# Attention, a routed expert layer and an MLP on one core: the second expert's weight loads move between the row gathers, and spare products are added ahead of the first slots

## Chip, cores and metric

One core of a Trainium2 chip runs one program. The metric is the device time of an execution in microseconds (us); the table below has the runs of the kernel before and the execution that the profiler recorded.

## What is computed

Three layers follow each other. All data is float32.

```python
# x: (8, 8, 512, 64), state: (8, 8, 32, 64)
a = softmax(x @ state.T / 8);   xread = a @ state          # each token reads the state
a2 = softmax(state @ x.T / 8);  sread = a2 @ x             # each state row reads the tokens
x = concatenate([xread, sread], axis=2)                    # to 4608 rows of 512

logits = normalize(x) @ normalize(expert_emb).T / tau      # 8 experts
e = argmax(logits); gate = softmax(logits)[e]
x = gate * (relu(x @ w1[e]) @ w2[e])                       # w1[e]: 512 x 1024, w2[e]: 1024 x 512

h = x @ w_in                                               # 512 x 2048
out = (h * clip(h + 3, 0, 6) / 6) @ w_out                  # 2048 x 512
```

## The kernel before, in words

All engines run side by side and wait for each other by semaphores that are written out by hand; the order of the work on each engine is the order of the code.

**Attention stage.** 16 groups g = 2b + q: batch b, heads 4q to 4q+3. For a group TensorE makes the scores (`scores`, lines 513 and 519), turns them (`turn_scores`, `turn_weights`, lines 541, 527 and 533) and makes both reads (`reads`, lines 550 and 554); line 550's last product raises the semaphore `pe_xr`, once per group. SyncE loads the inputs of a group and stores the rows of x to `x_rows` in device memory (lines 290 to 341). On VectorE, `rows_out` and `state_rows` follow each `pe_xr`. `state_rows` sums the heads' shares of the logits: a reduction alone for q = 0 (line 1053), for q = 1 a reduction (1055) and an addition of 128x32 elements (`lg + lgs`, line 1058). Behind it in VectorE's order stand two small steps and four products (line 1068) that free PSUM bank 3, for which TensorE's line 527 waits.

**Expert weights.** Each set of weights is 8 chunks of 128x1024 (512 KB), four of w1 and four of w2. GpSimd splits each chunk into a high and a low part: a cast (`tensor_copy`, lines 404 and 438) and a subtraction of two tensors in SBUF (`lo_part`, line 397), which raises `w_ready`. Two slots of SBUF hold two sets. Sets 0 and 1 (the first two experts) are loaded by GpSimd's own queue during the attention stage (`load_early`, line 422): 16 chunks, through the two buffers of `raw`, chunk n + 1 after `pe_xr` has reached n + 2, and from chunk 13 on through the first buffer alone, each load after the split ahead of it. The second buffer is then free for `r_x`, the last 256 rows of x, which SyncE loads behind a wait for `w_ready` at 12 (line 331). Sets 2 to 9 are loaded by SyncE behind all stores of gathered rows (line 348) and split by GpSimd in `split_set` (line 408), each after the last slot of the expert whose place it takes.

**Routing.** About 30 dependent steps of VectorE (lines 1102 to 1174) with a few products of TensorE (lines 588 to 618) sort the tokens by expert. The tokens of each expert fill whole slots of 128 rows; there are 41 slots. `slot_token` (line 1156) tells which row of x goes where, and the two tables that TensorE reads come shortly behind it (`tables_made`).

**Gathers.** GpSimd gathers the rows of each slot from `x_rows` (line 451): slots 0 and 1 into `xs`, the others through a ring of four buffers to `x_slots` in device memory (SyncE, line 346), from where ScalarE's queue loads them two slots ahead (`load_rows`, line 883). A gather waits for the store that frees its buffer. After the 41 gathers GpSimd scatters 34 tiles of token words (line 457), reads them back (line 460), and goes on to `split_set(2, ...)`.

**Slots.** For each slot TensorE turns x (`turn_x`, line 634), makes 24 products with w1 (`first_products`, line 646), turns the hidden rows (`turn_hidden`, line 670) and makes 24 products with w2 (`second_products`, line 677). ScalarE and VectorE split each turned operand (lines 902 and 1180, 909 and 1191). The first two slots are written out ahead of the loop (lines 695 to 700). The MLP follows (lines 748 to 799).

Of the kernel before, what the change touches and what calls it, by code (L numbers as in the profile page):

```python
# [35 lines left out]
B, H, S, NS, D = 8, 8, 512, 32, 64  # L36
DM = H * D
KD = DM // P
# [6 lines left out]
SLOT_TILES = TILES + E - 1  # L45
# [8 lines left out]
RAW = 1024  # L54
RING = 4
CHUNKS = KD + KE // 2
BOTH = 12
SETS = E + HALF
SCALE = 1.0 / float(np.sqrt(D))
WORK = 10146  # L60
# [9 lines left out]
def program(nc, xT_in, x_in, st_in, stT_in, embT_in, tau_in, w1_in, w2_in, win_in, wout_in, out):  # L70
# [5 lines left out]
    with ExitStack() as ctx:  # L76
# [207 lines left out]
        def load_raw(eng, n_set, c, buffer, loaded):  # L284
            src, two = raw_chunk(n_set, c)
            if two:
                buffer = buffer.rearrange("p (k n) -> p k n", k=2)
            eng.dma_start(buffer, src).then_inc(loaded, 16)

        @block.sync  # L290
        def _(sp):
            sp.dma_start(embT[:], embT_in.rearrange("(k p) e -> p k e", p=P)).then_inc(emb_in, 16)
            sp.dma_start(tau[:], tau_in.to_broadcast((P, 1))).then_inc(emb_in, 16)

            def store(b, q):

                g = 2 * b + q
                sp.wait_ge(xq_copied, g + 1)
                sp.dma_start(x_rows_b[b][:, :, q * QC:(q + 1) * QC] if isinstance(b, int) else
                             x_rows_b[bass.ds(b, 1), :, :, q * QC:(q + 1) * QC].rearrange("a p t c -> (a p) t c"),  # L300
                             xq[q]).then_inc(x_stored[q], 16)
                sp.wait_ge(sr_copied, 4 * (g + 1))
                dst = s_rows_b[b] if isinstance(b, int) else s_rows_b[bass.ds(b, 1)].rearrange("a h s d -> (a h) s d")
                sp.dma_start(dst[q * HQ:(q + 1) * HQ], sr[q]).then_inc(x_stored[q], 16)

            def group(b, q, earlier):
                g = 2 * b + q

                wait_count(sp, pe_se, g - 1)
                src = xT_in[bass.ds(b, 1), 2 * q:2 * q + 2].rearrange("a k p s -> (a p) k s")  # L310
                sp.dma_start(xT[q], src).then_inc(a_loaded[q], 16)
                sp.dma_start(stT[q], stT_in[bass.ds(b, 1), q:q + 1].rearrange("a c p k s -> (a c p) k s"))\
                  .then_inc(a_loaded[q], 16)
                wait_count(sp, pe_sr, g - 1)
                sp.dma_start(xtok[q], x_in_b[bass.ds(b, 1), :, :, q * QC:(q + 1) * QC].rearrange("a p t c -> (a p) t c"))\
                  .then_inc(b_loaded[q], 16)
                sp.dma_start(bd[q][:, 0:QO], st_in[bass.ds(b, 1), q:q + 1].rearrange("a c p n -> (a c p) n"))\
                  .then_inc(b_loaded[q], 16)
                if earlier:
                    store(b - 1, q)  # L320

            for q in range(2):
                group(0, q, False)
            with sp.Fori(1, B) as b:
                for q in range(2):
                    group(b, q, True)


            for q in range(2):
                sp.wait_ge(x_stored[q], 2 * 16 * (B - 1))  # L330
            sp.wait_ge(w_ready, BOTH)
            last = P - NS
            sp.dma_start(r_x[:, 0], x_rows[XTILES * P:(XTILES + 1) * P, :]).then_inc(st_earlier, 16)
            sp.dma_start(r_x[0:last, 1], x_rows[(XTILES + 1) * P:(XTILES + 1) * P + last, :]).then_inc(st_last, 16)
            for q in range(2):

                sp.wait_ge(sr_copied, 4 * (2 * B - 1 + q))
                for h in range(HQ):
                    c0 = q * QC + h * D
                    sp.dma_start(r_x[last:P, 1, c0:c0 + D], sr[q][h * NS:(h + 1) * NS, :]).then_inc(st_last, 16)  # L340
                store(B - 1, q)

            for j in range(2, SLOT_TILES):
                first = 0 if j % 4 >= 2 else 1
                sp.wait_ge(gathered[j % 4], 16 * (j // 4 + 1 - first))
                sp.dma_start(x_slots[j * P:(j + 1) * P, :], gat[j % 4]).then_inc(slots_stored[j % 4], 16)

            for n_set in range(2, SETS):
                for c in range(CHUNKS):
                    sp.wait_ge(w_ready, n_set * CHUNKS + c + 1 - (RING if n_set > 2 or c >= RING else c + 1))  # L350
                    load_raw(sp, n_set, c, raw_ring[c % RING], raw_loaded[c % RING])

        @block.gpsimd
        def _(pool):
# [61 lines left out]
                pool.wait_ge(w2_free, n_set - 1)  # L416
                split_part(n_set, slot, range(KD, CHUNKS))

            def early_buffer(n):
                return n % 2 if n < BOTH else 0  # L420

            def load_early(n):
                pool.wait_ge(pe_xr, min(n + 1, 2 * B))
                earlier = [k for k in range(n) if early_buffer(k) == early_buffer(n)]
                if earlier:
                    pool.wait_ge(w_ready, earlier[-1] + 1)
                load_raw(pool, n // CHUNKS, n % CHUNKS, raw_ring[early_buffer(n)], raw_early[early_buffer(n)])

            load_early(0)
            for n in range(2 * CHUNKS):  # L430
                if n < BOTH:
                    load_early(n + 1)
                slot, c = n // CHUNKS, n % CHUNKS
                whole = raw_ring[early_buffer(n)]
                uses = len([k for k in range(n + 1) if early_buffer(k) == early_buffer(n)])
                pool.wait_ge(raw_early[early_buffer(n)], 16 * uses)
                at = slot * WSLOT + c * RAW + (W1H if c < KD else W2H - KD * RAW)
                pool.tensor_copy(W[:, at:at + RAW], whole).then_inc(hi_made, 1)
                pool.wait_ge(hi_made, n + 1)
                lo_part(slot, c, whole)  # L440
                if BOTH <= n < 2 * CHUNKS - 1:
                    load_early(n + 1)

            pool.wait_ge(tokens_listed, 1)
            for q in range(2):
                pool.wait_ge(x_stored[q], 2 * 16 * B)
            for j in range(SLOT_TILES):
                first = 0 if j % 4 >= 2 else 1
                if j // 4 > first:
                    pool.wait_ge(slots_stored[j % 4], 16 * (j // 4 - first))  # L450
                pool.indirect_dma_start(xs[j] if j < 2 else gat[j % 4], None, x_rows,  # L451
                                        bass.IndirectOffsetOnAxis(ap=slot_token[:, j:j + 1], axis=0))\
                    .then_inc(xs_first[j] if j < 2 else gathered[j % 4], 16)

            pool.wait_ge(tokens_sorted, 1)
            for t in range(TILES):
# [49 lines left out]
        def _(pe):  # L506
# [166 lines left out]
            def second_products(j):  # L673
# [8 lines left out]
                for half in range(2):  # L682
# [8 lines left out]
                    if half == 1:  # L691
                        with pe.Else():
                            unused().then_inc(tiles_done, 1)

            pe.wait_ge(tables_made, 2)
            turn_x(0, 0)
            first_products(0)
            turn_x(1, 1)
            turn_hidden(0)
            first_products(1)  # L700

            def both(j, par):
# [612 lines left out]
```

## Time and profile before

| | us |
|---|---|
| median of 3 runs | 1459.33 |
| lowest and highest | 1457.16, 1460.54 |
| the profiled execution's own time | 1456.15 |
| span in its profile | 1454.4 |
| TensorE busy | 1371.9 (94%) |
| VectorE, ScalarE, GpSimd busy | 571.0 (39%), 313.3 (22%), 422.1 (29%) |
| mean granted TensorE clock | 0.979 |

In the profile TensorE is PE (its weight loads PEld), VectorE DVE, ScalarE ACT, GpSimd POOL and SyncE SP. Times of rows are counted from the start of the span. A row of the timeline has the start, the duration, the engine, the line of the kernel, the operation with output and inputs, and in brackets how long the engine was idle before and what ended it. A mean granted clock of 1.0 is 2.4 GHz, 0.5 is 1.2 GHz.

### The profile page before, as it was taken

Reading aid. Unit: us, or ns where it says so; the run is one execution under the profiler, and the core shown is the slowest. Engines: PE = TensorE matmul, PEld = TensorE weight load, DVE = VectorE, ACT = ScalarE, POOL = GpSimd, SP = SyncE. Lnnn points to the kernel's source line nnn. Section 1 sums busy time; section 2 is a strip of 40 time slices with the busy share of each in tenths; the row PEclk is TensorE's granted clock in tenths of the full one; section 3 lists DMA queues with packets and bytes.
Section 4 is the critical chain, followed back from the end, with each engine's and each line's share of the span. In section 5 each row is a group of like instructions: output and inputs, shape, how many; then the busy total and the mean of one; then the engine's idle time right before and its main releaser. Section 6 shows DMA issues by size and latency. Waiting matters only on the chain. (4 is left out here: it accounts for less than half of the span.)

```text
span 1454.4 us, 19882 instructions
## 1 busy us (share of the span) xinstructions
PE 1371.9 (94%) x6421; PEld 1120.4 (77%) x6422; DVE 571.0 (39%) x1005; ACT 313.3 (22%) x643; POOL 422.1 (29%) x348
## 2 busy tenths in 40 slices
PE   7888479999999999997999999999999999999996
PEld 5566358888888888885888878888788887888886
DVE  6777522222222222225444444344444444443443
ACT  4555312222222222223111111111111111111111
POOL 2445244653488351767202020020200202001010
PEclk9999779999999999998999999999999999999999
DMA  6778278822355332534101010010100101001000
GB/s 217 251 259 256 88 212 284 249 46 101 102 175 184 111 114 87 178 130 140 29 0 59 1 58 0 0 58 0 58 0 0 58 0 58 0 2 42 1 29 15
DMA packets 71964, 132.67 MB, mean 91 GB/s; under 512 B 10528, under 2 KB 31072, under 8 KB 71936
## 3 DMA queue, kind: packets, MB, share of 16 engines
q1 hardware_dynamic: 48208, 74.25, 15.3%
q0 software_dynamic: 12208, 37.08, 8.3%
q10 hardware_dynamic: 11520, 20.98, 4.7%
q8 instruction: 17, 0.28, 0.1%
q14 instruction: 11, 0.09, 0.0%
HBM read 93.36 MB, written 38.85 MB: 91 GB/s over the span
## 5 line engine op out<-in xcount | busy, mean ns | idle before, releaser
L774 PE MATMUL PS<-weights,operands 128*128 128x512 f32 x1632 | 397.0, 392 | 2.8 <-DVE operands L1226 2.8
L760 PE MATMUL PS<-operands,weights 128*128 128x512 f32 (+1 forms) x1728 | 395.5, 379 | 0.0
L760 PEld LDWEIGHTS PS<-operands,weights 128*128 128x128 f32 x1728 | 315.2, 189 | 61.5
L774 PEld LDWEIGHTS PS<-weights,operands 128*128 128x128 f32 x1632 | 303.6, 188 | 68.3 <-DVE operands L1226 3.6
L478 POOL DMA_INDIRECT out<-work,sorted_words x34 | 33.4, 983 | 678.1 <-ACT work L967 670.4
L961 ACT ACTIVATE operands<-work 128x512 fp32r<-128x512 f32 (+1 forms) x144 | 87.7, 609 | 635.4 <-DVE work L1220 635.4
L646 PE MATMUL PS<-weights,operands 128*128 x888 | 216.1, 400 | 3.3 <-DVE operands L1180 3.3
L1218 DVE TENSOR_SCALAR work<-PS 128x512 f32<-128x512 f32 (+1 forms) x144 | 95.3, 662 | 314.2 <-PE PS L760 314.2
L677 PE MATMUL PS<-weights,operands 128*128 x888 | 212.1, 395 | 0.9 <-DVE operands L1191 0.9
L646 PEld LDWEIGHTS PS<-weights,operands 128*128 128x128 f32 x888 | 166.8, 191 | 38.3 <-issue 3.9
L677 PEld LDWEIGHTS PS<-weights,operands 128*128 128x128 f32 x888 | 164.0, 188 | 34.4 <-issue 1.2
L1226 DVE TENSOR_TENSOR operands<-work,operands 128x512 fp32r<-128x512 f32 (+1 forms) x144 | 97.0, 674 | 103.8 <-ACT operands L961 103.8
L397 POOL TENSOR_TENSOR weights<-raw_weights,weights 128x1024 fp32r<-128x1024 f32 x48 | 114.1, 2376 | 3.9
L1180 DVE TENSOR_TENSOR operands<-PS,operands 128x512 fp32r<-128x512 f32 x41 | 28.4, 692 | 219.2 <-ACT operands L902 219.2
L1220 DVE SCALAR_TENSOR_TENSOR work<-work,PS 128x512 f32<-128x512 f32 (+1 forms) x144 | 94.8, 658 | 4.9
L896 ACT ACTIVATE work<-PS 128x512 f32<-128x512 f32 x82 | 44.6, 598 | 186.0 <-PE PS L646 186.0
L909 ACT ACTIVATE operands<-PS 128x512 fp32r<-128x512 f32 x82 | 44.7, 597 | 180.3 <-PE PS L670 174.0
L1186 DVE COPY work<-PS 128x512 f32<-128x512 f32 x41 | 28.3, 691 | 134.2 <-PE PS L677 133.6
L404 POOL CAST weights<-raw_weights 128x1024 fp32r<-128x1024 f32 x32 | 34.2, 1070 | 149.7 <-POOLq L411 119.0
L397 POOL TENSOR_TENSOR weights<-work,weights 128x1024 fp32r<-128x1024 f32 x32 | 64.2, 2008 | 2.6
L1191 DVE TENSOR_TENSOR operands<-PS,operands 128x512 fp32r<-128x512 f32 x82 | 52.9, 686 | 17.1 <-ACT operands L909 17.1
L451 POOL DMA_INDIRECT work<-x_rows,slot_token x41 | 39.1, 954 | 70.0 <-DMA x_slots<-work 43.4
(160 smaller groups left out, 892.2 us busy)
## 6 DMA issues: line engine op xcount, KB each, us to landing
raw_weights<-in_w SPq DMA_DIRECT2D x24, 512.0 KB, 3.4
work<-in_w SPq DMA_DIRECT2D x24, 512.0 KB, 3.4
y_slots<-work ACTq DMA_DIRECT2D x41, 256.0 KB, 2.2
x_slots<-work SPq DMA_DIRECT2D x39, 256.0 KB, 4.0
work<-x_slots ACTq DMA_DIRECT2D x39, 256.0 KB, 2.8
work<-in_xT SPq DMA_DIRECT2D x16, 512.0 KB, 4.1
work<-in_x SPq DMA_DIRECT2D x16, 512.0 KB, 4.8
raw_weights<-in_w POOLq DMA_DIRECT2D x16, 512.0 KB, 3.8
```

The source lines that it names most:

```text
L397: pool.tensor_tensor(W[:, at + lo:at + lo + RAW], whole, f32(W[:, at + hi:at + hi + RAW]), ALU.subtract).then_inc(w_ready, 1)
L646: return pe.matmul(PS[:, 1 + n, :], x[:, k], W[:, bass.ds(off + (w + k * FE + n * 512), 512)], start=(k == 0 and x is xTh and w == W1H), s ...
L677: return pe.matmul(PS[:, 5, :], h[:, k], W[:, bass.ds(off + (w + k * DM), 512)], start=(k == 0 and h is hTh and w == W2H), stop=(k == KE - ...
L760: mm = pe.matmul(PS[:, up_bank(s, f), 0:n], W[:, c0:c0 + P], y[k][:, 0:n], start=(k == 0 and y is yTh and w == W1H), stop=(k == KD - 1 and ...
L774: mm = pe.matmul(PS[:, 4 + t, :], g[f % 2][:, t * P:(t + 1) * P], W[:, c0:c0 + DM], start=(f == 0 and g is gh and w == W2H), stop=(f == 15 ...
L896: act.activation(hid[:, n * 512:(n + 1) * 512], PS[:, 1 + n, :], ACT.Relu).then_inc(relu_done, 1)
L909: act.activation(ops[:, 1024 + n * 512:1536 + n * 512], PS[:, 3 + n, :], ACT.Copy)\
L961: act.activation(gh[f % 2][:, 0:n], hact[f % 2][:, 0:n], ACT.Copy).then_inc(gh_made, 1)
L1191: dve.tensor_tensor(ops[:, 2048 + n * 512:2560 + n * 512], PS[:, 3 + n, :], f32(ops[:, 1024 + n * 512:1536 + n * 512]), ALU.subtract)\
L1218: dve.tensor_scalar(clip[f % 2][:, 0:n], h, 3.0, 0.0, ALU.add, ALU.max).then_inc(clip_done, 1)
L1220: dve.scalar_tensor_tensor(out=hact[f % 2][:, 0:n], in0=clip[f % 2][:, 0:n], scalar=6.0, in1=h, op0=ALU.min, op1=ALU.mult).then_inc(act_do ...
L1226: dve.tensor_tensor(gl[f % 2][:, 0:n], hact[f % 2][:, 0:n], f32(gh[f % 2][:, 0:n]), ALU.subtract)\
```

## The change

Sets 0 and 1 are no longer loaded alike. Set 0's eight chunks are loaded and split in the attention stage, chunk n + 1 after `pe_xr` has reached 2n + 1, chunk 0 without a wait. SyncE's wait goes from 12 to 8. Set 1's first two loads are issued behind the gather of slot 5; then each of the next eight gathers is followed by a split of set 1 and the issue of the load two chunks on. The other gathers follow. On TensorE 18 products of 128x256 in bfloat16 that nothing reads run ahead of the wait for the tables, 8 between the first slot's turn and its products, and 16 ahead of the second slot's products.

```diff
--- before.py
+++ after.py
@@ -54,7 +54,6 @@
 RAW = 1024
 RING = 4
 CHUNKS = KD + KE // 2
-BOTH = 12
 SETS = E + HALF
 SCALE = 1.0 / float(np.sqrt(D))
 WORK = 10146
@@ -328,7 +327,7 @@
 
             for q in range(2):
                 sp.wait_ge(x_stored[q], 2 * 16 * (B - 1))
-            sp.wait_ge(w_ready, BOTH)
+            sp.wait_ge(w_ready, CHUNKS)
             last = P - NS
             sp.dma_start(r_x[:, 0], x_rows[XTILES * P:(XTILES + 1) * P, :]).then_inc(st_earlier, 16)
             sp.dma_start(r_x[0:last, 1], x_rows[(XTILES + 1) * P:(XTILES + 1) * P + last, :]).then_inc(st_last, 16)
@@ -416,41 +415,50 @@
                 pool.wait_ge(w2_free, n_set - 1)
                 split_part(n_set, slot, range(KD, CHUNKS))
 
-            def early_buffer(n):
-                return n % 2 if n < BOTH else 0
-
             def load_early(n):
-                pool.wait_ge(pe_xr, min(n + 1, 2 * B))
-                earlier = [k for k in range(n) if early_buffer(k) == early_buffer(n)]
-                if earlier:
-                    pool.wait_ge(w_ready, earlier[-1] + 1)
-                load_raw(pool, n // CHUNKS, n % CHUNKS, raw_ring[early_buffer(n)], raw_early[early_buffer(n)])
+                load_raw(pool, n // CHUNKS, n % CHUNKS, raw_ring[n % 2], raw_early[n % 2])
+
+            def split_early(n):
+                slot, c = n // CHUNKS, n % CHUNKS
+                pool.wait_ge(raw_early[n % 2], 16 * (n // 2 + 1))
+                at = slot * WSLOT + c * RAW + (W1H if c < KD else W2H - KD * RAW)
+                pool.tensor_copy(W[:, at:at + RAW], raw_ring[n % 2]).then_inc(hi_made, 1)
+                pool.wait_ge(hi_made, n + 1)
+                lo_part(slot, c, raw_ring[n % 2])
 
             load_early(0)
-            for n in range(2 * CHUNKS):
-                if n < BOTH:
+            for n in range(CHUNKS):
+                if n + 1 < CHUNKS:
+                    pool.wait_ge(pe_xr, 2 * n + 1)
+                    wait_count(pool, w_ready, n)
                     load_early(n + 1)
-                slot, c = n // CHUNKS, n % CHUNKS
-                whole = raw_ring[early_buffer(n)]
-                uses = len([k for k in range(n + 1) if early_buffer(k) == early_buffer(n)])
-                pool.wait_ge(raw_early[early_buffer(n)], 16 * uses)
-                at = slot * WSLOT + c * RAW + (W1H if c < KD else W2H - KD * RAW)
-                pool.tensor_copy(W[:, at:at + RAW], whole).then_inc(hi_made, 1)
-                pool.wait_ge(hi_made, n + 1)
-                lo_part(slot, c, whole)
-                if BOTH <= n < 2 * CHUNKS - 1:
-                    load_early(n + 1)
+                split_early(n)
 
             pool.wait_ge(tokens_listed, 1)
             for q in range(2):
                 pool.wait_ge(x_stored[q], 2 * 16 * B)
-            for j in range(SLOT_TILES):
+
+            def gather_x(j):
                 first = 0 if j % 4 >= 2 else 1
                 if j // 4 > first:
                     pool.wait_ge(slots_stored[j % 4], 16 * (j // 4 - first))
                 pool.indirect_dma_start(xs[j] if j < 2 else gat[j % 4], None, x_rows,
                                         bass.IndirectOffsetOnAxis(ap=slot_token[:, j:j + 1], axis=0))\
                     .then_inc(xs_first[j] if j < 2 else gathered[j % 4], 16)
+
+            ahead = 6
+            for j in range(ahead):
+                gather_x(j)
+            for n in range(2):
+                load_early(CHUNKS + n)
+            for n in range(CHUNKS):
+                gather_x(ahead + n)
+                split_early(CHUNKS + n)
+                if n + 2 < CHUNKS:
+                    pool.wait_ge(w_ready, CHUNKS + n + 1)
+                    load_early(CHUNKS + n + 2)
+            for j in range(ahead + CHUNKS, SLOT_TILES):
+                gather_x(j)
 
             pool.wait_ge(tokens_sorted, 1)
             for t in range(TILES):
@@ -692,11 +700,20 @@
                         with pe.Else():
                             unused().then_inc(tiles_done, 1)
 
+            def spare(count):
+
+                for _ in range(count):
+                    pe.matmul(PS[:, 7, 0:256], ones_bf[:], counts_mask[:, 0].rearrange("p t e -> p (t e)")[:, 0:256],
+                              start=True, stop=True)
+
+            spare(18)
             pe.wait_ge(tables_made, 2)
             turn_x(0, 0)
+            spare(8)
             first_products(0)
             turn_x(1, 1)
             turn_hidden(0)
+            spare(16)
             first_products(1)
 
             def both(j, par):
```

## Rows read from the trace of the kernel before

**Rows 1.** The page's 40 slices of the span: TensorE's busy tenths and granted clock.

```profile
PE   7888479999999999997999999999999999999996
PEclk9999779999999999998999999999999999999999
```

**Rows 2.** Stretches between GpSimd's load issues, L1058 alone: length, VectorE busy, clock, DMA share, GB/s.

```profile
26.40:36.46 10.06, 2.01 (x1) 1.00 0.90 274
...
45.43:56.70 11.27, 1.88 (x1) 0.85 0.69 224
...
120.66:130.72 10.06, 1.88 (x1) 1.00 0.82 267
130.72:139.08 8.36, 0.00 (x0) 1.00 0.75 243
139.08:147.45 8.37, 0.19 (x1) 1.00 0.82 254
```

**Rows 3.** Timeline of all engines, 47 to 52 us.

```profile
47.15 2.35 POOL L397 TENSOR_TENSOR weights<-raw_weights,weights 128x1024 fp32r<-128x1024 f32 x1
...
47.66 1.88 DVE L1058 TENSOR_TENSOR logits<-logits,work 128x32 f32 x1 [0.16 <-DVE work L1055]
...
51.11 0.72 PE L527 MATMUL PS<-ident,work 128*128 128x128 f32 x4 [1.76 <-DVE work L1068]
```

**Rows 4.** Timeline of all engines, 141 to 144 us.

```profile
141.30 0.19 DVE L1058 TENSOR_TENSOR logits<-logits,work 128x32 f32 x1 [0.15 <-DVE work L1055]
...
142.79 1.03 POOL L438 CAST weights<-raw_weights 128x1024 fp32r<-128x1024 f32 x1 [2.98 <-DMA raw_weights<-in_w]
...
143.06 0.66 PE L527 MATMUL PS<-ident,work 128*128 128x128 f32 x4
```

**Rows 5.** Timeline of TensorE from the routing's end to the first slots, and a later slot.

```profile
184.68 1.34 PE L618 MATMUL PS<-work 128*128 128x82 bf16 x17 [0.99 <-DVE work L1151]
190.49 1.09 PE L634 MATMUL PS<-ident,work 128*128 128x128 f32 x4 [4.47 <-DMA work<-x_rows,slot_token]
193.52 7.98 PE L646 MATMUL PS<-weights,operands 128*128 x24 [1.94 <-DVE operands L1180]
...
204.65 7.31 PE L646 MATMUL PS<-weights,operands 128*128 x24 [1.31 <-DVE operands L1180]
...
230.78 5.74 PE L646 MATMUL PS<-weights,operands 128*128 x24
```

**Rows 6.** Stretches of half a microsecond: PE, PEld, DVE, ACT, POOL busy, PEclk, DMA share, GB/s.

```profile
198.00:198.50 0.50, 0.50 (x3) 0.41 (x2) 0.00 (x0) 0.00 (x0) 0.00 (x0) 0.65 1.05 385
...
205.00:205.50 0.50, 0.50 (x3) 0.45 (x2) 0.04 (x1) 0.00 (x0) 0.00 (x0) 0.67 1.26 250
...
208.50:209.00 0.50, 0.50 (x3) 0.38 (x3) 0.00 (x0) 0.00 (x0) 0.45 (x1) 0.91 0.90 348
```

**Rows 7.** Timeline of TensorE in the attention stage: waits at L513 and L527.

```profile
29.14 1.98 PE L513 MATMUL PS<-work 128*128 128x512 f32 x4 [1.33 <-DMA work<-in_stateT]
...
68.03 1.99 PE L513 MATMUL PS<-work 128*128 128x512 f32 x4 [1.54 <-DMA work<-in_stateT]
...
140.88 1.98 PE L513 MATMUL PS<-work 128*128 128x512 f32 x4 [0.37 <-DMA work<-in_stateT]
...
151.37 0.63 PE L527 MATMUL PS<-ident,work 128*128 128x128 f32 x4 [2.49 <-DVE work L1068]
```

**Rows 8.** Waits of TensorE, 0 to 164 us: us in total, times, longest.

```profile
PE PS L513 <- DMA work<-in_stateT: 7.3, 9, 1.5
```

**Rows 9.** Timeline of GpSimd: last gather, first split of set 2, of set 3.

```profile
271.71 0.94 POOL L451 DMA_INDIRECT work<-x_rows,slot_token  x1 [2.77 <-DMA x_slots<-work]
...
347.40 1.03 POOL L404 CAST weights<-raw_weights 128x1024 fp32r<-128x1024 f32 x1 [23.16 <-POOLq L411]
...
396.57 1.04 POOL L404 CAST weights<-raw_weights 128x1024 fp32r<-128x1024 f32 x1 [17.88 <-POOLq L411]
```

**Rows 10.** A stretch of ten microseconds during the gathers, columns as in rows 6.

```profile
230.00:240.00 10.00, 10.00 (x51) 8.39 (x50) 2.67 (x4) 2.66 (x5) 3.77 (x4) 1.00 0.86 257
```

## The prediction

> **What bounds the kernel now.** I read the page first: TensorE is busy for 94% of the span, and nearly without a break from about 210 us on; its granted clock is low only in slices 5 and 6 of 40, besides single dips [rows 1]. So time can be won only ahead of 210 us: in the attention stage (to 156 us), in the routing (156 to 186 us, a chain of small VectorE steps that the diff leaves alone) and in the first slots. The chain of waits is of no use here, as it holds one DMA of under 1 us; I went by stretches instead.
>
> GpSimd takes a step in the attention stage each time a group's reads (pe_xr) are done, so its load issues mark the groups. Cut at these marks, the stage falls into two kinds of stretch [rows 2]. The plain ones last 8.36 us. The six that end in pe_xr 3, 5, 7, 9, 11 and 13 last 10.06, 11.27, 10.22, 10.22, 10.07 and 10.06, together 61.90 us. In each of these six VectorE's add of the logits (L1058, 32 elements a row) takes 1.88 to 2.04 us. The same add takes 0.19 us in the stretch from 139.08, and that stretch lasts 8.37. What differs is GpSimd: the add ends within 0.05 us of the end of GpSimd's subtraction L397 (47.66 + 1.88 = 49.54 against 47.15 + 2.35 = 49.50) [rows 3], while at 141.30 GpSimd has nothing to do until a load lands at 142.79 [rows 4]. VectorE is shut out while GpSimd subtracts. Behind the add stand, in VectorE's order, the two csum steps and the four products L1068; TensorE's transposes L527 wait for those (1.76 us in rows 3, no wait in rows 4). At 51.8 us the clock fell for some 3 us after this wait, which is why that one stretch has 11.27 us at a mean clock of 0.85 [rows 2].
>
> After the routing, TensorE waits 4.47 us for the first gather, does the first slot's 24 products in 7.98 us and the second's in 7.31, against 5.74 in the plain slots [rows 5]. The granted clock is 0.5 (1.2 GHz) until 198.3, full (2.4 GHz) to 205.2, 0.5 again to 208.5, then full [rows 6].
>
> **The change part by part.**
> *Splits in the attention stage.* There are 8 instead of 16, and load n+1 and split n now wait for pe_xr 2n+1, an odd count. L1058 runs only behind an even one, some 2.1 us after it; L397 runs from 1.7 to 4.1 us after its count. So of the six collisions none is left. The odd counts have had these splits all along, in stretches of 8.36 us, so they cost nothing there. The last split is an exception: load 7 is issued only at count 13, lands some 3.6 us later (as loads 13 to 15 do now), and L397 then runs from 5.4 to 7.8 us behind the count; the next L1058 is due at 8.4 + 2.1 = 10.5. No collision.
> The price of a stretch without it: 8.36, by the one at 139.08, would make 61.90 - 6 x 8.36 = 11.7 us. But in five of the six TensorE also waited 0.59 to 1.54 us for the transposed state to arrive (L513; 1.33 in the first, 1.54 the longest), against 0.37 in the control [rows 7]. Part of that lay beside VectorE's stall and comes to light now. If each wait w stays as it is, a stretch lasts 8.0 + w (8.37 with the control's 0.37); with 1.33, 0, 1.54, 0.59, 0.76 and 1.13 that makes 53.35, a gain of 8.5 us. If the waits vanish, because a 512 KB load per even count is gone, the stretches last 48.0: a gain of 13.9. I take w = 0.6, since the bytes per time stay the same (4.2 MB in 16.7 us for 4.7 MB in 18.4): 51.6 us, a **gain of 10.3 us**.
> *The stage's edges.* Load 0 now goes at about 13 us instead of 18.4; from 15 to 19 us the DMA engines stand idle, so 0. SyncE's wait falls from 12 to 8 splits. Split 7 ends 7.8 us behind count 13, while the two loads behind that wait also need the stores of batch 6, which land some 9 us behind count 14: 0. The splits 13 to 15 that leave the tail have stood beside nothing that VectorE needed: 0.
> *Spare products.* There are 18, 8 and 16 of 256 columns in bfloat16. The nearest row is the product of 512 columns: 5.74/24 = 0.239 us at the full clock and, from the first slot, some 0.43 at the low one; half of each gives 0.12 and 0.21. The 18 start at 186.0 behind the last L618, last 3.8 us at the low clock and end at 189.9, ahead of the gather's landing at 190.49: no cost. The clock came back after 4.8 us of unbroken work the first time and after 3.9 us the second [rows 5, 6]; with L618's last batch in front there are now 5.2 us of it from 184.68. I therefore expect the full clock by 190. That gives turn_x 0.60 for 1.09 (0.5 us gained), then the 8 spares (1.0 us) lie in the 1.9 us in which ScalarE and VectorE split x, and the 24 products take 5.74 for 7.98 (2.24 gained). The 16 take 1.9 us in a gap of 1.31 (0.5 lost with what overlaps), and the second 24 take 5.74 for 7.31 (1.57 gained). Sum 0.5 + 2.24 - 0.5 + 1.57 = **3.8 us**. Bounds: if no spare raises the clock, the 16 last 3.4 us and I lose 2.1; with everything kept and the 16 hidden, 4.3.
> Whether the clock holds over the transposes is the open point. The trace has a gap of 2.5 us (148.87 to 151.37) with no fall, and one of 1.76 (49.35 to 51.11) with one, so gaps decide nothing by length alone [rows 3, 7]. The Trainium skill, TensorE: Matmul & The Clock Gate, Part 4: PE-mode transpose, says that transposes don't count as work for the gate; the same page (What's actually happening) says that the moment of the rise differs from run to run. By that rule 7 us with mere transposes and spares could leave the first 24 products low, and the sum would be near the lower bound just given.
> *Eight loads and splits between gathers.* Gathers 0 to 5 keep their times. Two loads of 512 KB follow at 194.4 + 0.6, then eight rounds of one gather (0.94 + 0.30), one split (1.05 + 0.08 + 2.35) and one load issue (0.75): 5.5 us each, 44 us, where the same eight gathers took 17. GpSimd so ends its gathers some 26 us later than 272.6 [rows 9]. Nobody needs them sooner: slot 6 is turned at about 261 and each later one 12.3 us on, against one gather per 5.5 us. Then come 34 scatters, the reload, and the split of set 2, which waited 23.16 us for expert 0's last slot; it starts some 3 to 7 us late. TensorE first needs set 2 some 6 us after expert 1's last products at 396.57; its first half, split from 347.40 on in 13 us, was ready by 360.4; and ahead of set 3 GpSimd stands idle for another 17.88 us (set 3's first split is the row at 396.57) [rows 9]. Cost 0; if that cover were gone, each microsecond would be one. The 16th split is also awaited by SyncE's loads of set 2, which stand behind the last store of a gather (about 300) anyway.
> *Contention.* Between 195 and 235 us the DMA engines are busy at 0.86 to 0.91 (the least is 230 to 240) [rows 10], and 4.2 MB come on top. The first 1 MB (3.5 us at 300 GB/s) falls on the load of slot 2, issued at 196.74, and on the store of slot 3. Slot 2's rows landed by about 201.3 (4.6 us) and are needed at 211.8 - 3.8 = 208.0: room for 6.7 us. Nothing else is needed sooner. Cost 0; upper bound 2 us.
>
> **Sum.** 10.3 + 3.8 = 14.1 us off the profiled run's own 1456.15 us: 1442.0. The median of the runs shown is 1459.33, 3.2 us over the profiled one, so on their level **1445.2 us**. The sum's own range is 1441 to 1449 (8.5 to 13.9, and 2 to 4.3).
>
> **Rivals.**
> 1. *The clock doesn't hold* (no spare helps, or it falls in the gap ahead of the first 24 products). For it: the fall at 51.8 and the rule above. Against: 5.2 us of unbroken work. 10.3 - 2.1 = 8.2 at worst: 1451.
> 2. *Arrivals take the stall's place*: L513 waits longer as TensorE arrives sooner. For it: 7.3 us of such waits [rows 8] and a DMA share of 0.8 in the stage. Against: the control, with the same traffic, waited 0.37. If two thirds of the gain go, 3.5 + 3.8: 1452 to 1454.
> 3. *The change doesn't do what it says in the attention stage*: the slow add isn't GpSimd's doing. Against: six ends that agree within 0.05 us. 3.8 us alone: 1455.5.
> 4. *Slower: GpSimd becomes late with set 2.* Place: between the last gather and split set 2, if loads interleaved with gathers wait for each other. It decides from the point where GpSimd is 23 + 42 = 65 us later than now instead of 26, a round of 10 us instead of 5.5; rounds of 13 us would make it 87 late, 22 too many, less the 14 gained: 1467. Against: loads now land 3.6 to 4.2 us after their issue.
>
> **How the numbers follow.** Forecast 0.62, rival 1 0.15, rival 2 0.11, rival 3 0.05, rival 4 0.05, and 0.02 for no case. The range leaves out rivals 3 and 4, a third of rival 2 and some of the tails: 1441 to 1453.5. A measurement of this kernel can tell 0.2%, 2.9 us, from no change; all of the forecast and of rival 1 and most of 2 and 3 are beyond it. So faster 0.88, same 0.07, slower 0.05.
>
> **What would show it.** L1058 at 0.19 us eight times, and the stretches between counts all at 8.0 to 9 us; TensorE's wait at L527 for VectorE gone in every second group, the one at L513 not above 1 us in the mean; the routing 30 us as before; granted clock 1.0 from ahead of the first slot's products on, and both first sets of 24 at 5.74; slot 2 turned with no wait; GpSimd's wait ahead of set 2 near 0 and TensorE without a wait there. The prediction is wrong if L1058 stays long, if L513's waits grow by more than a microsecond each, if the clock falls between the first two slots, or if TensorE waits for weights or rows after 210 us.

## The result and the profile after

The changed kernel takes 1446.45 us (median of 5 runs, 1444.58 to 1449.16) against 1459.33 before: a ratio of 0.9918, 95% interval 0.990 to 0.9936, or 12.9 us less. The profiled execution took 1444.58 us with a span of 1442.8, 11.6 us under the span before.

The page's two lines answer to [rows 1]. Where the clock was at 7 tenths in two slices, it is now at 5 in one, and TensorE is at 9 tenths of busy time in the sixth slice instead of 7; the second slice and the nineteenth rose by one tenth, and the others are as before:

```profile
PE   7988499999999999998999999999999999999996
...
PEclk9999599999999999998999999999999999999999
```

The next view has stretches of the attention stage with VectorE's addition alone (its line is now 1075; length, VectorE busy, clock, DMA share, GB/s). I cut them at VectorE's first step behind each count, because GpSimd no longer marks them all. The first six are the ones with the addition that follow the even counts 2 to 12; the last two end at counts 15 and 16. They answer to [rows 2].

```profile
25.85:35.38 9.53, 0.19 (x1) 1.00 0.78 254
43.70:52.16 8.46, 0.19 (x1) 1.00 0.72 236
60.46:68.90 8.44, 0.19 (x1) 1.00 0.80 253
77.19:86.15 8.96, 0.19 (x1) 1.00 0.82 273
94.43:103.41 8.98, 0.19 (x1) 1.00 0.81 275
111.70:120.43 8.73, 0.19 (x1) 1.00 0.78 251
...
128.72:137.43 8.71, 0.19 (x1) 1.00 0.63 203
137.43:147.25 9.82, 0.00 (x0) 0.83 0.33 105
```

The addition is short everywhere. None of the six is down to the plain 8.3, and the very last stretch took 9.82 us, at a clock of 0.83, where it had 8.30 before. The timeline of all engines in one of the six shows what is left, where [rows 3] had a wait of 1.76 us at the transposes:

```profile
96.92 0.19 DVE L1075 TENSOR_TENSOR logits<-logits,work 128x32 f32 x1 [0.15 <-DVE work L1072]
...
97.06 1.98 PE L521 MATMUL PS<-work 128*128 128x512 f32 x4 [0.93 <-DMA work<-in_stateT]
...
99.24 0.63 PE L535 MATMUL PS<-ident,work 128*128 128x128 f32 x4
```

TensorE's transposes (now line 535) wait for nobody; the scores ahead of them wait 0.93 us for the transposed state. The last stretch, in TensorE's timeline, has the same gap of 2.49 us as [rows 7], but here the clock fell after it, and the reads took 3.73 us for 2.21:

```profile
141.54 0.63 PE L535 MATMUL PS<-ident,work 128*128 128x128 f32 x4 [2.49 <-DVE work L1085]
142.00 0.60 PE L541 MATMUL PS<-ident,work 128*128 128x128 f32 x4
143.39 3.73 PE L558 MATMUL PS<-work 128*128 128x292 f32 x8 [0.79 <-issue]
```

TensorE from the routing's end, which answers to [rows 5]:

```profile
176.37 1.34 PE L626 MATMUL PS<-work 128*128 128x82 bf16 x17 [0.99 <-DVE work L1168]
177.51 3.64 PE L706 MATMUL PS<-counts_mask,ones_bf 128*128 128x256 bf16 x18
182.14 0.63 PE L642 MATMUL PS<-ident,work 128*128 128x128 f32 x4 [0.98 <-DMA work<-x_rows,slot_token]
182.60 1.04 PE L706 MATMUL PS<-counts_mask,ones_bf 128*128 128x256 bf16 x8
184.71 5.75 PE L654 MATMUL PS<-weights,operands 128*128 x24 [1.07 <-DVE operands L1197]
190.30 0.60 PE L642 MATMUL PS<-ident,work 128*128 128x128 f32 x4
191.15 1.15 PE L678 MATMUL PS<-ident,work 128*128 128x128 f32 x8 [0.25 <-ACT work L913]
192.13 1.91 PE L706 MATMUL PS<-counts_mask,ones_bf 128*128 128x256 bf16 x16
193.80 5.70 PE L654 MATMUL PS<-weights,operands 128*128 x24
```

The 18 spares end 0.98 us ahead of the gather's rows, the first turn is already fast, and both sets of 24 take 5.7 us. The granted clock, in half microseconds as in [rows 6], rose 4.2 us into this unbroken work, and stayed up:

```profile
179.00:179.50 0.50, 0.50 (x4) 0.37 (x3) 0.47 (x2) 0.00 (x0) 0.50 (x1) 0.50 0.00 0
180.50:181.00 0.50, 0.50 (x5) 0.34 (x3) 0.45 (x2) 0.00 (x0) 0.50 (x1) 0.89 1.11 270
...
181.50:182.00 0.50, 0.00 (x0) 0.00 (x0) 0.16 (x1) 0.00 (x0) 0.50 (x1) 1.00 0.69 98
```

GpSimd's timeline, answering to [rows 9], has the last gather, the reload behind the scatters, and the first split of set 2 with no idle time ahead of it:

```profile
292.29 0.94 POOL L445 DMA_INDIRECT work<-x_rows,slot_token  x1 [0.55 <-DMA x_slots<-work]
...
343.58 1.82 POOL L468 DMA_DIRECT2D sorted_words<-by_expert  x1 [7.05 <-issue]
345.40 1.06 POOL L403 CAST weights<-raw_weights 128x1024 fp32r<-128x1024 f32 x1
```

It starts some 10 us later than expert 0's last slot would allow (347.40 - 12.5 = 334.9), and TensorE has no wait for weights or rows behind 200 us.

**Where the time went.** This table is worked out from the profiles, for the two kernels and all experiments (us). "First" is the time of count 1; "six" the stretches behind the even counts 2 to 12; "seven" the plain ones up to count 14; "last two" those up to 16; "routing" ends with the token list; "slots" goes from there to the turn of slot 2; "rest" to the end of the span. "Falls" are the stretches of low granted clock between 20 us and the routing's own low one. The six of the kernel before are 62.4 us by this cut, and 61.90 by the cut of the prediction.

| kernel | first | six | seven | last two | routing | slots | rest | falls |
|---|---|---|---|---|---|---|---|---|
| before | 18.1 | 62.4 | 58.3 | 16.8 | 30.8 | 25.5 | 1242.6 | at 51 |
| changed | 17.8 | 53.1 | 57.8 | 18.5 | 30.8 | 21.3 | 1243.5 | at 143 |
| changed, again | 20.6 | 52.7 | 58.2 | 19.7 | 30.8 | 21.4 | 1243.4 | at 146 |
| moved, no spares | 18.1 | 55.2 | 57.8 | 17.4 | 30.8 | 23.7 | 1244.4 | none |
| spares only | 17.8 | 62.6 | 58.1 | 18.7 | 30.8 | 21.3 | 1243.7 | at 30, 153 |
| subtraction behind addition | 20.2 | 52.9 | 58.9 | 20.1 | 30.8 | 24.4 | 1243.5 | at 145 |
| even counts | 20.0 | 63.6 | 58.3 | 21.8 | 30.8 | 21.4 | 1243.3 | at 52, 73, 148, 158 |
| two loads only | 17.9 | 54.4 | 57.8 | 19.1 | 30.7 | 22.2 | 1244.3 | at 30, 143 |
| state store later | 18.3 | 52.4 | 58.0 | 17.0 | 30.8 | 21.4 | 1243.4 | none |
| spares in gap | 18.0 | 53.4 | 57.8 | 17.8 | 30.8 | 21.5 | 1244.4 | none |
| both of these | 20.5 | 53.6 | 57.8 | 17.2 | 30.8 | 21.5 | 1244.4 | none |
| without the 18 | 17.9 | 53.8 | 58.1 | 17.6 | 30.8 | 22.7 | 1243.5 | none |
| without the 16 | 20.2 | 52.1 | 57.8 | 18.8 | 30.8 | 21.1 | 1244.3 | at 145 |
| all gathers first | 18.2 | 57.1 | 57.8 | 19.3 | 30.8 | 21.5 | 1243.4 | at 31, 147 |

Between the two profiled executions the six gave 9.3 us, the edges ahead of count 14 0.8, the last two took back 1.8 (the fall at 143), the first slots gave 4.15, and the rest took 0.9. The rest goes in part with the clock, which is low for some time between 645 and 685 us in each trace: the five traces with 20.5 us of it have 1244.3 or 1244.4, the other experiments and the changed kernel, with 10.2 to 17.1 us, 1243.3 to 1243.7. The 1242.6 of the kernel before stands alone, and why is open.

### The profile page after: what moved, and what is told of

Read it like the earlier page. It is cut to its first block and busy times, and to the rows that moved or that the text cites. A ratio compares the mean times of both kernels' runs of the same rounds, so it can differ in the third digit from the quotient of the medians.

```text
span 1442.8 us, 19958 instructions
## 1 busy us (share of the span) xinstructions
PE 1372.7 (95%) x6463; PEld 1120.7 (78%) x6464; DVE 560.2 (39%) x1005; ACT 313.4 (22%) x643; POOL 422.6 (29%) x348
## 5 line engine op out<-in xcount | busy, mean ns | idle before, releaser
L1208 DVE TENSOR_TENSOR operands<-PS,operands 128x512 fp32r<-128x512 f32 x82 | 52.9, 686 | 17.6 <-ACT operands L926 17.5
```

Of the source, the lines that this page charges most:

```text
L1208: dve.tensor_tensor(ops[:, 2048 + n * 512:2560 + n * 512], PS[:, 3 + n, :], f32(ops[:, 1024 + n * 512:1536 + n * 512]), ALU.subtract)\
```

## The experiments

The times are medians; the ratio is to the kernel before, run beside them on the same chip. The experiments ran in three groups, and the kernel before had medians of 1457.58, 1457.52 and 1457.82 us there.

**The moved loads without the spares.** All three calls of `spare` are taken out.

```diff
-            spare(18)
             pe.wait_ge(tables_made, 2)
             turn_x(0, 0)
-            spare(8)
             first_products(0)
...
             turn_hidden(0)
-            spare(16)
```

> The changed kernel without its 42 spare products; the moved loads stay. Theory (two independent gains, about 8.3 us ahead of the routing's end and 4.15 us in the first slots): 8 to 9 us below the kernel before, so 1450 to 1451.5, and 3.5 to 4.5 us above the changed kernel; in the trace both first sets of 24 products are long again (7.3 to 8 us) and the attention stage is as in the changed kernel. Rival (the loads themselves also change the first slots, or the spares gave less than their stretch shows): the distance to the changed kernel is under 2 us.

Measured: 1450.93 us, ratio 0.9956 (0.9942 to 0.9969), so 6.7 us below the kernel before, and above the changed kernel by 3.8 to 5.5 us, according to which of its two ratios is taken (0.993, measured again below, or 0.9918). The rival fell. The moved loads alone gave 6.7 us and the spares alone 2.4 (below), 9.1 together, against 10 to 13 for the whole change; the intervals allow two separate gains. But the trace missed two things that I expected: the six stretches took 55.2 us, with waits of 1.16 us in the mean for the transposed state, and the second set was not long without spares:

```profile
186.60 7.98 PE L654 MATMUL PS<-weights,operands 128*128 x24 [1.94 <-DVE operands L1194]
...
197.46 5.76 PE L654 MATMUL PS<-weights,operands 128*128 x24 [1.04 <-DVE operands L1194]
```

**The spares alone, in the kernel before.** The function `spare` and its three calls are added to the kernel before, nothing else.

```diff
+            spare(18)
             pe.wait_ge(tables_made, 2)
             turn_x(0, 0)
+            spare(8)
             first_products(0)
...
             turn_hidden(0)
+            spare(16)
```

> The kernel before with the 42 spare products alone. Theory: 3.5 to 4.5 us below the kernel before (1455 to 1456), the slow logits addition and the six long stretches unchanged, both first sets of 24 products at 5.7 us. Rival (the clock's rise depends on the place of its own phase, so the spares help in some runs only): the mean gain is about 2 us, and a set at 7 us or more is seen in this trace.

Measured: 1455.15 us, ratio 0.9985 (0.9976 to 0.9994): 2.4 us, less than expected, though both sets take 5.7 us in the trace. The reason is in the table: without all three spares the slots' part took 25.5, 23.7 and 24.4 us, and the profile of before, from which I had read the price, was the longest of these. With them it took 21.3 to 21.5 in eight traces. In the ninth, of the run with two loads only, the clock rose only at 187.6 us, inside the first set: the turn took 1.09 us and the set 5.95, and the part 22.2. The mean difference is 3.0 us. So the rival has a point as well: the spares do not bring the clock up in time in every execution.

**GpSimd's subtraction held back until the addition is done.** All 16 loads and splits stay in the attention stage.

```diff
                 pool.wait_ge(hi_made, n + 1)
+                if n % 2 == 0 and n < BOTH:
+                    pool.wait_ge(lg_added, n + 2)
                 lo_part(slot, c, whole)
```

> The kernel before, all 16 loads and splits in the attention stage, but GpSimd's subtraction of a chunk that is split behind an even count waits until VectorE's addition of the logits is done. Theory (VectorE is shut out by the subtraction): the addition takes 0.19 us everywhere and the attention stage is 8 to 10 us shorter although it carries the same transfers, 1449.5 to 1451.5. Rival (the gain comes from 8 loads fewer in the stage, or from less GpSimd work in it): under 3 us gained. TensorE's waits at the transposed state are as in the changed kernel, 0.8 us in the mean of the six, if the loads at even counts don't matter for them, and over 1.2 us if they do.

Measured: 1453.16 us, ratio 0.9963 (0.9951 to 0.9975). The trace gives the mechanism without any load moved. The order of the two is now the other way round, and the addition is short:

```profile
100.77 0.19 DVE L1060 TENSOR_TENSOR logits<-logits,work 128x32 f32 x1 [0.15 <-DVE work L1057]
...
101.12 2.35 POOL L397 TENSOR_TENSOR weights<-raw_weights,weights 128x1024 fp32r<-128x1024 f32 x1 [0.93 <-DVE logits L1060]
```

The six stretches have 52.9 us, as in the changed kernel (53.1 and 52.7). So GpSimd's subtraction is the cause of the 9.3 us, and the number of loads is not. TensorE waited 0.78 us in the mean of the six for the transposed state, as in the changed kernel (0.80) with half the loads, but here it waited at six other counts as well: 12 waits and 8.4 us in all. The whole kernel gained 4.4 us only, half of what I expected and not much above the rival's 3, so it is the trace and not the time that decides between them; in the profiled execution 3.3 us went in the last two stretches (fall at 145) and 2.1 us ahead of count 1. Whether these account for the medians as well is open.

**The changed kernel with its splits behind even counts.**

```diff
-                    pool.wait_ge(pe_xr, 2 * n + 1)
+                    pool.wait_ge(pe_xr, 2 * n + 2)
```

> The changed kernel, with load n+1 and split n behind count 2n+2 instead of 2n+1, so that seven subtractions meet the addition again; everything else as changed. Theory: six or seven additions of 1.9 to 2.0 us, and 8 to 10 us given back: 1454.5 to 1456.5. Rival (fewer loads in the stage are the gain): within 3 us of the changed kernel.

Measured: 1463.07 us, ratio 1.0036 (1.0023 to 1.005), slower even than the kernel before, with half the transfers in the stage and the spares in place. One of seven collisions, from the timeline:

```profile
106.89 2.35 POOL L396 TENSOR_TENSOR weights<-raw_weights,weights 128x1024 fp32r<-128x1024 f32 x1
107.24 2.06 DVE L1075 TENSOR_TENSOR logits<-logits,work 128x32 f32 x1 [0.15 <-DVE work L1072]
```

The six took 10.5 us more than in the changed kernel and the last two, with the seventh collision, 3.3 more. The direction is as the theory has it, the size (15 to 17 us by the ratios) more than the 8 to 10 that I had expected: I had priced the stalls alone, and the clock fell behind two of them (at 52 and 73 us) and twice in the last two stretches. Another 2.2 us between the two profiled executions lie ahead of count 1, where this edit changes nothing. Here the choice between an odd and an even count weighs more than the whole change gains.

**Only two of the eight weight loads in the attention stage.** Chunks 2 to 7 of the first expert's weights are left out, and their splits work on old data.

```diff
-                pool.wait_ge(raw_early[n % 2], 16 * (n // 2 + 1))
+                pool.wait_ge(raw_early[n % 2], 16 if n < CHUNKS else 16 * (n // 2 - 2))
...
-                    load_early(n + 1)
+                    if n + 1 < 2:
+                        load_early(n + 1)
```

> The changed kernel with only the first two of the attention stage's eight weight loads; the other six are left out, so that the splits stand but work on old data (it leaves out chunks 2 to 7 of the first expert's weights). It asks what TensorE's waits for the transposed state (0.80 us in the mean of the six groups of the changed kernel, where I had taken 0.6) come from. Theory (issue time and latency of SyncE's own transfers; the weight loads are over by then): the six stretches keep 52.5 to 53.5 us and the time stays within 1.5 us. Rival (the weight loads compete with the state's): the waits fall under 0.3 us and the six stretches under 50.5.

Measured: 1446.84 us, ratio 0.9917 (0.9902 to 0.9932). My theory fell: of TensorE's waits for the state (us in total, times, longest; from 21 to 150 us) one is left, in the first group, where the changed kernel has eight:

```profile
PE PS L522 <- DMA work<-in_stateT: 2.4, 1, 2.4
```

```profile
PE PS L521 <- DMA work<-in_stateT: 5.7, 8, 1.5
```

The later five of the six stretches all lie between 8.44 and 8.46 us, against 43.57 / 5 = 8.71 in the changed kernel. So the weight loads do delay the state, although each is issued some 8 us ahead of the count at which TensorE waits. The loads in between seem to hand the delay on: from issue to landing, the load of the transposed state took 4.4 us in the median in the changed kernel (26 to 130 us) and 3.6 without the weight loads (38 to 130 us), and behind count 5, where a weight load goes out just ahead of it, the load of x took 4.84 us instead of 3.56. The gain is smaller than the rival had it (under 50.5 us for the six), as TensorE then waits for VectorE's products:

```profile
100.87 0.66 PE L536 MATMUL PS<-ident,work 128*128 128x128 f32 x4 [0.48 <-DVE work L1086]
```

Without the weight loads the five stretches are 1.3 us shorter in all; the first one had a wait of 2.39 and a fall of the clock and took 12.1, which hid it in this execution.

**The state rows' store behind the next loads.** On SyncE the store that waits for VectorE's last products is put behind the next group's loads of xT and of the transposed state.

```diff
                  .then_inc(x_stored[q], 16)
-                sp.wait_ge(sr_copied, 4 * (g + 1))
-                dst = s_rows_b[b] if isinstance(b, int) else s_rows_b[bass.ds(b, 1)].rearrange("a h s d -> (a h) s d")
-                sp.dma_start(dst[q * HQ:(q + 1) * HQ], sr[q]).then_inc(x_stored[q], 16)
...
                   .then_inc(a_loaded[q], 16)
+                if pending is not None:
+                    store_state(*pending)
                 wait_count(sp, pe_sr, g - 1)
```

> The changed kernel; on SyncE the store of a group's state rows, which waits for VectorE, is issued behind the next group's first two loads instead of ahead of them. Theory of the remaining waits (the load of the transposed state is issued too late because that store stands ahead of it on SyncE): the waits of the six groups fall from 0.80 to under 0.3 us each and the time falls by 2.5 to 4.5 us, to 1442 to 1444. Rival (its latency grows under the other transfers wherever it is issued): waits above 0.6, time within 1.5 us.

Measured: 1445.73 us, ratio 0.9927 (0.9913 to 0.994), no difference to the changed kernel. The rival held: the loads go out earlier, take longer (6.4 us in the median from issue to landing, against 4.4) and arrive when they did. The six waits have 0.69 us in the mean:

```profile
PE PS L530 <- DMA work<-in_stateT: 5.4, 8, 0.9
```

**Spares in the gap ahead of the last group.**

```diff
+            pe.wait_ge(consts, 11 + chunk_rows)
+            for _ in range(18):
+                pe.matmul(PS[:, 0, 0:256], ones_bf[:], counts_mask[:, 0].rearrange("p t e -> p (t e)")[:, 0:256],
+                          start=True, stop=True)
             turn_weights(B - 1, 1)
             reads(B - 1, 1)
```

> The changed kernel with 18 more spare products (into a free bank) in the 2.5 us gap ahead of the last group's turned weights, the gap after which the clock fell in four of the six traces so far (1.3 to 2.8 us lost in the last two stretches) and didn't in two. Theory (idle TensorE lowers the clock there): no fall in the last two stretches, which then take 16.8 to 17.4 us, and the median is 0.5 to 2 us lower. Rival (the fall depends on something else than this gap): it is still there in the trace; no difference.

Measured: 1445.01 us, ratio 0.9916 (0.9902 to 0.9929). TensorE's timeline: the gap is down to 0.53 us and the reads behind it have their 2.21 back.

```profile
140.09 2.13 PE L590 MATMUL PS<-counts_mask,ones_bf 128*128 128x256 bf16 x18
142.75 0.63 PE L535 MATMUL PS<-ident,work 128*128 128x128 f32 x4 [0.53 <-DVE work L1089]
...
144.60 2.21 PE L558 MATMUL PS<-work 128*128 128x292 f32 x8 [0.79 <-issue]
```

The last two stretches took 17.8 us, above the 16.8 to 17.4 expected, since one of them had a longer wait for the state. The expectation counted falls in four of six traces; over all traces without these spares the clock fell there in 8 of 12, and in none of 2 with them. That fits, but two traces are few, and the median doesn't stand clear of the changed kernel's. Not settled.

**Both of these.** The two edits above in one kernel.

> Both of the two edits before: the state store behind the next loads and the 18 spares in the gap. If both theories hold, 3 to 6 us below the changed kernel: 1440.5 to 1443.5. If only one holds, that one's gain.

Measured: 1444.1 us, ratio 0.9912 (0.9898 to 0.9925). It is the lowest median of all, but its interval overlaps both of the changed kernel's; no faster version is shown.

**The changed kernel again**, unedited, for the three beside it.

> The changed kernel itself, unedited, on the same chip as the three beside it, so that they can be compared with it. 11 to 13.5 us below the kernel before.

Measured: 1447.54 us, ratio 0.993 (0.9916 to 0.9944), 10.3 us below the kernel before. Both measurements of the change together say 10 to 13 us. In this execution count 1 came at 20.6 us instead of 17.8.

**Without the 18 spares.**

```diff
-            spare(18)
             pe.wait_ge(tables_made, 2)
```

> The changed kernel without the 18 spares behind the routing (8 and 16 stay). Theory (the 18 raise the clock by the first turn, after 5 us of unbroken work): without them the first 24 products start at the low clock and take 7 us or more, and the time is 1.5 to 3 us higher. Rival (the 8 would do): first set at 6.3 us or less, time within 1 us.

Measured: 1448.74 us, ratio 0.9939 (0.9924 to 0.9954), 1.2 us above the changed kernel beside it, within the intervals. The trace lies between theory and rival. The 8 spares and the set itself raise the clock, part of the way into the set:

```profile
182.43 1.09 PE L642 MATMUL PS<-ident,work 128*128 128x128 f32 x4 [4.55 <-DMA work<-x_rows,slot_token]
183.31 1.91 PE L706 MATMUL PS<-counts_mask,ones_bf 128*128 128x256 bf16 x8
185.46 6.48 PE L654 MATMUL PS<-weights,operands 128*128 x24 [0.24 <-issue]
```

The slots' part is 22.7 us, against 21.4: the 18 are worth 1.3 us there in this trace, less than half of what all three give.

**Without the 16 spares.**

```diff
             turn_hidden(0)
-            spare(16)
             first_products(1)
```

> The changed kernel without the 16 spares ahead of the second slot. They cost 0.5 us by themselves (1.9 us of work in a gap of 1.3). Theory (the fall at 205 us of the kernel before comes with that gap): the second set takes 7 us or more in most runs, and the median is 0.5 to 1.2 us higher. Rival (with the first set at the full clock no fall comes here; it didn't in the two traces without spares): second set at 5.75, and 0.3 to 0.6 us faster than the changed kernel.

Measured: 1446.66 us, ratio 0.9924 (0.9911 to 0.9937). The rival held in the trace: no fall, second set in 5.71 us, and the slots' part 0.3 us shorter (21.1).

```profile
195.28 5.71 PE L654 MATMUL PS<-weights,operands 128*128 x24 [1.09 <-DVE operands L1196]
```

The 0.9 us by the medians doesn't stand clear.

**All gathers but eight ahead of set 1.**

```diff
-            ahead = 6
+            ahead = SLOT_TILES - CHUNKS
```

> The changed kernel with set 1's loads begun only behind gather 32 instead of gather 5. It takes the moved transfers out of the first slots. Theory (they cost nothing there): within 1 us of the changed kernel, slot 2 turned at the same distance from the routing's end, set 1 ready some 30 us ahead of its first use. Rival (contention with the first slots' rows costs up to 2 us): 1 to 2 us faster.

Measured: 1447.62 us, ratio 0.9923 (0.991 to 0.9937), the same as the changed kernel beside it, with 21.5 us for the slots' part. The moved transfers cost the first slots nothing, and as little when they come last; set 1 was ready at 300.55 us (298.14 + 2.41), some 40 us before expert 0's last slot is through with its first weights (347.40 in [rows 9], less the 7.1 us by which slot 2 is turned earlier here).

## Why the prediction was right, and which terms were off

The forecast was 1445.2 us with a range of 1441 to 1453.5, and 1446.45 came out; 14.1 us were forecast, 12.9 measured (10.3 in the second measurement). The closeness of the number is in part luck. Between the two profiled executions, from which the terms were read, the gain was 11.6 us; and the three medians of the kernel before in the experiments lie 1.5 to 1.8 us below the 1459.33 to which the forecast is tied.

- **The stall.** Right, and shown from both sides: holding back the subtraction takes the six stretches to 52.9 us with all loads in place, and moving the splits to even counts brings 63.6 back. The Trainium skill, SBUF — State Buffer (SBUF: two separate sides), has the rule behind it: a VectorE instruction with two inputs in SBUF and a GpSimd instruction that reads SBUF need the same pair of ports, and whoever comes second waits for the whole instruction of the other. The trace agrees: in [rows 3] VectorE's addition ends 0.04 us behind GpSimd's subtraction. By that rule also a GpSimd instruction that comes second waits; this case's additions of 0.19 us are too short to show it.
- **The size of what is left.** I took w = 0.6 us for the wait at the transposed state; it was 1.46, 0.42, 0.37, 0.91, 0.93 and 0.69, or 0.80 in the mean, so the six took 53.1 us for 51.6. The bound for w unchanged (53.35) was the better number. I had argued that the bytes per time stay the same and yet took less than the old waits. My other bound, 48.0 us with no waits at all, could not be had: with the state there in time a stretch took 8.45 us and not 8.0, because TensorE then waits 0.48 us for VectorE. And 0.80 is one draw too: in the other traces with short additions and no fall at 30 us the six took between 52.1 and 55.2 us. What the waits hang on I had not known: they go with the weight loads that stayed (one wait of eight left without six of them), and not with the place of the store.
- **The edges: a term was missing.** I put the last stretches at 0. The clock can fall in the gap of 2.49 us there; it did in the changed kernel (1.8 us lost) and not in the profile of before. I had cited that very gap as one without a fall, and asked only what it meant for the first slots. Over 12 traces it fell in 8. The gap is the same in both kernels, so I take it to move profiles against each other more than medians; no run settles that.
- **The first slots.** 3.8 us forecast, 4.15 between the two profiles, 3.0 in the mean of all traces, 2.4 by the median of the spares alone. In the changed kernel's trace the sizes are as forecast: 18 spares hidden ahead of the rows, turn in 0.63, both sets at 5.7, 16 spares in 1.91 us. The Trainium skill, TensorE: Matmul & The Clock Gate, Part 4: PE-mode transpose, says that the full clock "doesn't engage" for transposes, and by that rule the first set could have stayed low. Here the clock rose at 180.6 us, ahead of the transposes; these took 0.63 us where they took 1.09 at the low clock, and the clock stayed up over them, 8 spares and 1.07 us of waiting. But the second set's 1.57 us was no steady price: the set was slow in the profile of before and not in two others without spares, so I had read one execution as a rule. Nor do the 16 spares earn it: without them the set took 5.71 us, and the slots' part was 0.3 us shorter.
- **GpSimd.** The cost of 0 was right, the lateness mis-sized. Counted from the first gather, the last one came 28.9 us later than before (113.8 for 84.9 us), not 26: most rounds took 5.7 to 5.9 us for 5.5, and GpSimd waited 3.03 us for the first chunk. With the 4.15 us of the first slots and less the old wait of 23.16, set 2 began 10 us late, not 3 to 7. The cover (42 us until its first use) held.
- **Rival 2** (arrivals take the stall's place) is in the result with 53.1 for 51.6 us, a small part of the 6.8 us I had allowed it. Rivals 3 and 4 did not come. Rival 1 did not come either in the changed kernel; its mild form, a clock that rises only within the first set, stands in one of nine traces with the spares and costs 0.7 to 0.9 us there.

## What to carry to other kernels

A tiny VectorE instruction that is ten times as long in some iterations as in others is a sign of a shared resource: look at what GpSimd does at its end, and shift one of the two by an iteration before anything is made smaller. When a stall is removed, price the stretch at what the next wait, as it stands in the same rows, allows. And a clock that changes by chance from run to run is read from several executions: the price of low clock in one profile is one draw.

## What I had not expected of the hardware

- The span's start comes in two lengths for the same instructions: count 1 comes at 17.8 to 18.3 us in nine traces and at 20.0 to 20.6 in five. In the latter four products of 512 columns take 3.2 to 3.6 us instead of 1.88, though the granted clock's column says 1.00 throughout. That column is no measurement there: the trace's first record of the clock stands at 9.6 to 10.9 us in the nine and at 15.2 to 16.3 in the five, and ahead of it the column has nothing to go by. The durations fit a clock that is low until that first record. TensorE's timeline of the changed kernel, measured again, and of its first profile:

```profile
12.48 3.62 PE L521 MATMUL PS<-work 128*128 128x512 f32 x4
```

```profile
11.51 1.88 PE L521 MATMUL PS<-work 128*128 128x512 f32 x4
```

- A load of 512 KB makes TensorE wait for another queue's transfer some 8 us behind its own issue, long after it has landed: without these loads seven of TensorE's eight waits there (0.2 to 1.5 us) are gone.
